# Pooled attention and mixer: full score tiles in two groups of banks, and key blocks of four tiles turned by VectorE alone

## The diff under test

The two `trio` tensors hold a whole tile's scores each, in turn, with one reduction and one exponential for a tile. Of tiles 0 to 3 all nine key blocks are turned by VectorE and moved by DMA; tiles 4 to 8 keep three blocks on TensorE. `stage` and `pT` are laid out so that each row of a transfer is contiguous. There are two buffers of probabilities instead of three. All values matmuls of a pair run in the next pair; the turned output shares its bank with the values. The loads of q, k and v are issued by ScalarE, and GpSimd cuts both queries before both keys.

```diff
-            LATE = 2
-            LATE_KTS = 3 * LATE
+            MOVED_KTS = (NKT, 6)
+            TURNED_FROM = 4
+            TURNED = NQT - TURNED_FROM
...
-            probs = [sb(f"probs{n}", [P, S]) for n in range(3)]
-            pT = [sb(f"pT{w}", [P, NKT, 4, SLOTS[w], BLOCK]) for w in range(2)]
-            stage = [sb(f"stage{w}", [P, LATE_KTS, 4, SLOTS[w], BLOCK]) for w in range(2)]
+            probs = [sb(f"probs{n}", [P, S]) for n in range(2)]
+            pT = [sb(f"pT{w}", [P, 4, NKT, SLOTS[w], BLOCK]) for w in range(2)]
+            stage = [sb(f"stage{w}", [P, 4, MOVED_KTS[w], SLOTS[w], BLOCK]) for w in range(2)]
...
-            ps_late = [trio[n][:, 0:2, 0:C3] for n in range(2)]
-            ps_early, ps_probs = trio[0][:, 2:3, 0:C3], trio[1][:, 2:3, 0:C3]
-            ps_turn, ps_out = solo[1], solo[0]
+            ps_scores = [trio[n][:, :, 0:C3] for n in range(2)]
+            ps_out, ps_probs, ps_halves = solo[0], solo[1][:, 0:C3], solo[1][:, C3:BANK]
...
-            ORDER = [*range(LATE_KTS, NKT), *range(LATE_KTS)]
-            PIECES = [(0, 1), (1, 3), (3, 6), (6, 9)]
-            EARLY_DONE = 1
-            W0_AT = {7: 0, 8: 1}
-            W0_AFTER = {0: 2, 1: 3}
-            W1_AT = {2: 0, 3: 1, 4: 2, 5: 3}
-            COPY_AT = {2: 0, 6: 1}
-            TURN_AT = 6
+            VALUES_AT = {0: (0, 0, 3), 1: (0, 3, 5), 2: (0, 5, 7), 3: (0, 7, 9),
+                         4: (1, 6, 9), 5: (1, 0, 2), 6: (1, 2, 4), 7: (1, 4, 6)}
+            COPY_AT = {3: 0, 7: 1}
+            Q_LOADS_AT, TURN_AT = 3, 8
...
                 def move(i, p, w):
                     if w == 0 and not (isinstance(i, int) and i == 0):
                         sp.wait_ge(out_full, 2 * i - 1)
                     sp.wait_ge(staged, NQT * i + (4, NQT)[w])
                     for a in range(4):
                         for c in range(4):
-                            sp.dma_start(pT[w][c * BLOCK:(c + 1) * BLOCK, 0:LATE_KTS, a, :, :]
-                                         .rearrange("p k s n -> p k (s n)"),
-                                         stage[w][a * BLOCK:(a + 1) * BLOCK, :, c, :, :]
-                                         .rearrange("p k s n -> p k (s n)")).then_inc(moved[w][p], 16)
+                            sp.dma_start(pT[w][c * BLOCK:(c + 1) * BLOCK, a, 0:MOVED_KTS[w], :, :]
+                                         .rearrange("p k s n -> p (k s n)"),
+                                         stage[w][a * BLOCK:(a + 1) * BLOCK, c, :, :, :]
+                                         .rearrange("p k s n -> p (k s n)")).then_inc(moved[w][p], 16)
...
                     if not first:
                         move(i - 1, 1 - p, 1)
                     move(i, p, 0)
-                    if not last:
-                        if not first:
-                            sp.wait_ge(out_full, 2 * i)
-                        for x in range(2):
-                            load_v(x, i + 1, 1 - p)
-                    if not (isinstance(i, int) and i >= PAIRS - 2):
-                        for x in range(2):
-                            sp.wait_ge(k_cut[x], i + 2)
-                            load_k(x, i + 2)
-                            sp.wait_ge(q_added[x], i + 2)
-                            load_q(x, i + 2)
 
                 each_pair(sp, pair)
-                sp.wait_ge(out_full, 2 * PAIRS - 2)
                 move(PAIRS - 1, 1, 1)
...
                     else:
-                        pool.wait_ge(scores_full, 3 * tiles(i, 0))
+                        pool.wait_ge(scores_full, tiles(i, 0))
+                        pool.wait_ge(k_cut[1], i + 1)
                     for x in range(2):
+                        cut_queries(x, i + 1, 1 - p)
+                    for x in range(2):
+                        if x == 1:
+                            pool.wait_ge(k_cut[0], i + 2)
                         cut_keys(x, i + 1, 1 - p)
-                        pool.wait_ge(k_cut[x], i + 2)
-                        cut_queries(x, i + 1, 1 - p)
...
-                def scores(i, p, t, c, begin=False):
+                def scores(i, p, t, begin=False):
 
                     n = tiles(i, t)
-                    if c == 0 and t < 2:
+                    if t < 2:
                         pe.wait_ge(k_cut[t], i + 1)
                         pe.wait_ge(q_cut[t], i + 1)
-                    if c == 0 and not (begin and t < 2):
-                        pe.wait_ge(probs_late, n - 1)
-                    if c == LATE and not (begin and t == 0):
-                        pe.wait_ge(probs_early, n)
+                    if not (begin and t < 2):
+                        pe.wait_ge(probs_done, n - 1)
                     parts = [(x, at, h) for x, at in query_cols(t) for h in range(2)]
-                    for e, (x, at, h) in enumerate(parts):
-                        mm = pe.matmul(chunk_bank(p, t, c), qT[x][p][h][:, at:at + P], kT[x][p][:, c * C3:(c + 1) * C3],
-                                       start=(e == 0), stop=(e == len(parts) - 1))
+                    for c in range(3):
+                        for e, (x, at, h) in enumerate(parts):
+                            mm = pe.matmul(score_banks(p, t)[:, c, :], qT[x][p][h][:, at:at + P],
+                                           kT[x][p][:, c * C3:(c + 1) * C3],
+                                           start=(e == 0), stop=(e == len(parts) - 1))
                     mm.then_inc(scores_full, 1)
 
-                def turn_probs(i, t, c, first):
+                def turn_probs(i, p, t, first):
 
                     n = tiles(i, t)
-                    pe.wait_ge(probs_early, n + 1)
-                    if not (first and t == 0):
-                        pe.wait_ge(pT_done[c], n)
+                    pe.wait_ge(probs_done, n + 1)
+                    if not (first and t == TURNED_FROM):
+                        pe.wait_ge(pT_done, copies(i, t))
+                    if t == TURNED_FROM and not first:
+                        if not (isinstance(i, int) and i == 1):
+                            pe.wait_ge(x_ready, i - 1)
                     for m in range(3):
-                        kt = 3 * c + m
-                        mm = pe.transpose(ps_probs[:, c - LATE, m * P:(m + 1) * P],
-                                          probs[t % 3][:, kt * P:(kt + 1) * P], ident[:, :])
+                        kt = MOVED_KTS[1] + m
+                        mm = pe.transpose(ps_probs[:, m * P:(m + 1) * P], probs[(p + t) % 2][:, kt * P:(kt + 1) * P],
+                                          ident[:, :])
                     mm.then_inc(probs_turned, 1)
...
-                def values(m, p, w, piece):
+                def values(m, p, w, lo, hi):
 
                     i = 2 * m + p
-                    lo, hi = PIECES[piece]
-                    if piece == 0:
+                    opens, closes = (0, MOVED_KTS[1])[w], (NKT, MOVED_KTS[1])[w]
+                    if lo == opens:
                         for x in range(2):
                             pe.wait_ge(v_in[x][p], 16 * (m + 1))
-                        for c in range(LATE, 3):
-                            pe.wait_ge(pT_done[c], tiles(i, (4, NQT)[w]))
-                    for n in range(lo, hi):
-                        kt = ORDER[n]
-                        if kt == 0:
-                            pe.wait_ge(moved[w][p], 256 * (m + 1))
+                        if w == 1:
+                            pe.wait_ge(pT_done, copies(i, NQT))
+                            pe.wait_ge(out_copied, 2 * i + 1)
+                        elif not (isinstance(i, int) and i == 0):
+                            pe.wait_ge(x_whole, i)
+                    if lo == 0:
+                        pe.wait_ge(moved[w][p], 256 * (m + 1))
+                    for kt in range(lo, hi):
+                        begin, end = kt == opens, kt == closes - 1
...
                         ahead = (i, p, t + 1) if t < MID else (i + 1, 1 - p, 0)
                         if not (last and t == MID):
-                            for c in range(3):
-                                scores(*ahead, c, begin=first and t < MID)
-                        for c in range(LATE, 3):
-                            turn_probs(i, t, c, first)
-                        if t in W0_AFTER and not first:
-                            values(m - 1 + p, 1 - p, 0, W0_AFTER[t])
-                        if t in W1_AT and not first:
-                            if W1_AT[t] == 0:
-                                pe.wait_ge(out_copied, 2 * i - 1)
-                            values(m - 1 + p, 1 - p, 1, W1_AT[t])
+                            scores(*ahead, begin=first and t < MID)
+                        if t in VALUES_AT and not first:
+                            values(m - 1 + p, 1 - p, *VALUES_AT[t])
                         if t == TURN_AT and not first:
                             turn_out(i - 1)
-                        if t == TURN_AT + 1 and not first:
+                        if t >= TURNED_FROM:
```

(173 more changed lines are left out.)

26 lines of the change are left out of this document (8 added, 18 removed).

## The program it belongs to

```python
def _attn_ref(q, k, v):                       # (4, 8, 1152, 64) each, fp32
    q_pool = q.reshape(B, H, S // 2, 2, D).mean(axis=3)        # 576 queries
    scores = scale * np.matmul(q_pool, k.transpose(0, 1, 3, 2))  # 576 x 1152
    scores = scores - np.max(scores, axis=-1, keepdims=True)
    attn = np.exp(scores)
    attn = attn / (np.sum(attn, axis=-1, keepdims=True) + 1e-09)
    return np.matmul(attn, v)

def _moe_ref(x, U, V, w_ch1, w_ch2):          # x: (4, 576, 512) from the heads
    xt = x.transpose(0, 2, 1)
    h = xt @ U @ V
    u = x + h.transpose(0, 2, 1)
    return u + np.maximum(u @ w_ch1, 0.0) @ w_ch2   # 512 -> 2048 -> 512
```

## Baseline

| what | before |
|---|---|
| time, median of 3 runs | 940.7 us (938.55 to 941.77) |
| the profiled execution: its time, its span | 940.48 us, 938.7 us |
| granted clock, mean share of full speed | 0.988 |
| attention, 60 to 460 us: PE, DVE, ACT, POOL busy | 370.0, 325.5, 257.1, 262.0 of 400 us |
| the same stretch: DMA busy share, rate | 0.83, 215 GB/s |
| MLP, 520 to 938 us: PE, DVE, ACT busy | 414.7, 92.4, 70.4 of 418 us |
| copy of a turned block group on ScalarE (L459) | 144 times, 491 ns each |
| transfers of half 1 and half 0 (L202) | 256 of 120.0 KB, 256 of 96.0 KB |

### Its profile

One profiled execution on the slowest core, in us unless ns is written; L12 is line 12 of the kernel. 1 busy time (PEld: TensorE's weight loads), 2 busy tenths in 40 slices (PEclk: granted clock), 3 DMA queues, 4 the chain that ended last, 5 costly groups with the idle time before them and its releaser, 6 DMA issues. The chain is left out here.

```text
span 938.7 us, 15391 instructions
## 1 busy us (share of the span) xinstructions
PE 875.1 (93%) x5408; PEld 715.8 (76%) x5408; DVE 486.9 (52%) x831; ACT 385.6 (41%) x911; POOL 344.0 (37%) x209
## 2 busy tenths in 40 slices
PE   4969989999989799898998999999999999999998
PEld 3646767767767577676764789998989998989997
DVE  5948868789878888778852521321221321321111
ACT  4746756666657666666641441111111111111110
POOL 5578466866568665786204651000000000000000
PEclk9989999999999999999999999999999999999999
DMA  6687877899786988889556600000000000000101
GB/s 251 167 206 216 232 220 198 210 243 244 214 223 180 243 230 222 207 202 240 141 134 198 222 1 1 35 1 1 35 1 1 34 0 0 34 0 5 30 1 34
DMA packets 129666, 118.60 MB, mean 126 GB/s; under 512 B 10336, under 2 KB 112736, under 8 KB 129632
## 3 DMA queue, kind: packets, MB, share of 16 engines
q1 hardware_dynamic: 129632, 118.14, 46.5%
HBM read 56.75 MB, written 4.72 MB: 65 GB/s over the span
## 5 line engine op out<-in xcount | busy, mean ns | idle before, releaser
L831 DVE SCALAR_TENSOR_TENSOR hT<-trio,hT 128x384 fp32r<-128x384 f32 x96 | 53.5, 557 | 274.4 <-ACT hT L775 274.4
L354 PE MATMUL solo<-pT,v_keysA 128*64 128x256 f32 x576 | 164.2, 397 | 28.7 <-DMA pT<-stage 27.4
L688 PE MATMUL trio<-w_hi,hT 128*128 128x512 f32 x576 | 179.1, 392 | 0.0
L775 ACT ACTIVATE hT<-trio 128x384 fp32r<-128x384 f32 x96 | 47.3, 492 | 306.2 <-PE trio L677 306.2
L502 DVE TENSOR_REDUCE part_max<-trio 128x1 f32<-128x768 f32 x144 | 136.2, 946 | 69.8 <-PE trio L323 68.8
L354 PE MATMUL solo<-pT,v_keysB 128*64 128x256 f32 x576 | 164.2, 397 | 0.0
L516 DVE STREAM_TRANSPOSE stage<-probs 128x768 f32<-128x768 f32 x144 | 139.9, 971 | 17.4 <-DMA pT<-stage 15.5
L677 PE MATMUL trio<-uT_hi,w_hi 128*128 128x384 f32 x384 | 131.0, 341 | 0.0
L677 PE MATMUL trio<-uT_lo,w_hi 128*128 128x384 f32 x384 | 129.4, 337 | 0.0
L677 PE MATMUL trio<-uT_hi,w_lo 128*128 128x384 f32 x384 | 128.8, 335 | 0.0
L449 ACT ACTIVATE probs<-trio,neg_max 128x768 f32<-128x768 f32 x144 | 128.8, 894 | 0.0
(11 more groups left out here) (83 smaller groups left out, 1476.5 us busy)
## 6 DMA issues: line engine op xcount, KB each, us to landing
pT<-stage SPq DMA_DIRECT2D x256, 120.0 KB, 3.8
pT<-stage SPq DMA_DIRECT2D x256, 96.0 KB, 2.2
q_rawA<-in_q_dram SPq DMA_DIRECT2D x16, 576.0 KB, 7.8
k_rawA<-in_k_dram SPq DMA_DIRECT2D x16, 576.0 KB, 6.8
q_rawB<-in_q_dram SPq DMA_DIRECT2D x16, 576.0 KB, 11.5
k_rawB<-in_k_dram SPq DMA_DIRECT2D x16, 576.0 KB, 9.2
w_raw<-in_moe_w_ch_dram SPq DMA_DIRECT2D x16, 512.0 KB, 9.6
v_keysA<-in_v_dram SPq DMA_DIRECT2D x16, 288.0 KB, 3.0
```

What stands on the lines that cost most here:

```text
L354: mm = pe.matmul(ps_out[x * D:(x + 1) * D, 0:2 * P].rearrange("p (a n) -> p a n", a=4), v_keys[x][p][:, kt, :], pT[w][:, kt, :, s:s + 2, : ...
L688: mm = pe.matmul(ps_acc[:, n, :], hT[:, a, f % 2, n * P:(n + 1) * P], w2[b][:, f, :], start=(f == 0 and e == 0), stop=(f == NF - 1 and e = ...
L775: nc.scalar.activation(hT[:, 0, f % 2, :], ps_h[:, f % 2, 0:C3], ACT.Relu).then_inc(h_hi, 1)
L831: nc.vector.scalar_tensor_tensor(out=hT[:, 1, f % 2, :], in0=ps_h[:, f % 2, 0:C3], scalar=0.0, in1=hT[:, 0, f % 2, :].bitcast(F32), op0=AL ...
```

## Measured

Slower: a run takes 4.7% more time than it did.

The changed kernel took 984.71 us (median of 4 runs, 978.45 to 987.45), the kernel before 939.62 us in the same comparison: a ratio of 1.047, 95% interval 1.0409 to 1.0531. The forecast was 907 us; the kernel became slower.

A forecast was written before the change was run, and what follows sets the result against it. The prediction took a loop of scores, maxima, exponentials and freed banks as the bound; its terms gave about 28.0 us a pair, 1.5 to 2.7 us less, times 16 pairs 25 to 43 us: 907 us, range 882 to 930.

The forecast's parts named there:

- Step 1, what bounds the kernel: Attention part: no engine full; a loop of scores, maxima, exponentials and freed banks bounds a tile, 3.28 us; transfers add waits.
- the sum: Attention, per pair: four tiles about 2.7 us, five about 2.6 us, plus 1.1, 1.7 and 1.5 us: about 28.0 us.
- Step 2, the loads on ScalarE: ScalarE's queue in attention: six loads a pair, about 0.4 us each to issue, 1.5 us of it not hidden.
- Step 3, the engines' terms: Attention tiles: reduction of 1152 about 1.35 us, exponentials about 1.21 us, VectorE turn on four tiles about 1.4 us.
- The 2.7 us at the better end of its gain: Attention part: predicted saving of 1.5 to 2.7 us a pair, times 16 pairs 25 to 43 us.
- Step 4, the way to a slower end: ScalarE's queue adds up everything in series, two probability buffers: 3.4 us a tile, about 955 us; chance of slower 0.10.
- More bytes: Transfers between `stage` and `pT`: a pair moves 4.3 MB instead of 3.5 MB, in longer rows.

## Review

### Why the prediction was wrong

**The main cause.** The loads of q, k and v were moved from SyncE's queue to ScalarE's, and with that to another time. A pair of heads has two rounds of 16 transfers, which carry the blocks that VectorE has turned from its buffer `stage` to `pT`, where TensorE reads them: those of tiles 0 to 3 (half 0) and those of tiles 4 to 8 (half 1). Before, SyncE issued the loads between the two rounds: in one pair of the trace the first started at 216.5 us, 6.8 us before half 1. Now ScalarE issues v and k within a microsecond of the start of half 1, and q 10 us later, and the loads run on the same transfer engines beside half 1. In the profiled pair it took 22 us (211.85 to 234.0 us) until VectorE, which has to write into the same `stage` at tile 4 of the next pair, could go on; it stood still for 8.6 us. Over 60 to 460 us these waits were 68.5 us on VectorE and 55.5 us on TensorE, where the kernel before has 15.3 and 25.2 us. With the loop's loads put back into SyncE's queue, and so off ScalarE, the changed kernel took 922.4 us and not 984.7 us. With the loads alone moved to ScalarE (and GpSimd's order that goes with it), the kernel before took 1026.9 us and not 942.3 us.

The Trainium skill, page "DMA: Bandwidth & Descriptors", section "Issuing engines are not separate DMA queues", says that transfers issued by different engines "will ultimately run on the same 16 DMA engines and interleave with each other". The trace agrees: the median transfer of half 1 landed after 6.7 us beside full loads and after 2.7 us where the loads were cut to 16 of 128 rows.

**Step 1, what bounds the kernel.** The prediction named a loop of scores, maxima and exponentials. That loop was there, but so was a second path: turn, transfer, `stage` free again. It was seen (25.2 us of waits before the values matmuls), but only as a wait that the transfers add. Here the step failed: the sum had no term for this path, and the 5.7 us a pair that VectorE lost on it are more than all that the change saved (2.6 us: a pair took 29.2 us before and 26.6 us in the changed kernel with loads of 16 rows, where VectorE did not wait for transfers).

**Step 2, the loads on ScalarE.** They were priced by the time that ScalarE needs to issue them, about 0.4 us each and 1.5 us a pair that is not hidden. Measured were 0.34 to 0.39 us each, a gap of 2.2 us for four, and 1.2 us a pair that VectorE waited after it. The price was about right, but it is the small one. What counted is what the loads do once they are issued, and beside which transfers. With the issues kept and 16 of 128 rows loaded, the kernel took 901.5 us.

**Step 3, the engines' terms.** These held one by one. One maximum was put at 1.35 us and took 1.34 us; one exponential at 1.21 us and took 1.22 us; the turn of nine blocks at 1.4 us and took 1.37 us. The sum of 28.0 us a pair is also what the changed kernel takes with its loads in SyncE's queue (448.2 us of attention in 16 pairs), but that agreement is partly luck: this run has no issues on ScalarE, for which the sum held 1.5 us, and still 2.5 us a pair of VectorE's waits for transfers, for which it held nothing. The case that the sum describes, issues on ScalarE and no such waits, is nearest to the run with loads of 16 rows: 26.6 us a pair, so the sum was about 1.4 us too large there.

By itself the sum gives about 916 us (29.5 less 28.0 us, 16 times, off 940.7 us). The 2.7 us at the better end of its gain has no working, and 907 us is the middle of the two ends. With the loads in SyncE's queue, the new banks, the single operations and the turns by VectorE are a gain of about 2.4% (1.9 to 3.0%), which the place of the loads turned into a loss of 4.7%.

**Step 4, the way to a slower end.** The prediction saw ScalarE adding up everything in series, with transfers already busy 0.83 of the time. ScalarE was not the place: it was busy 174.9 of 400 us after, 257.1 us before, and with the same queue on ScalarE but loads of 16 rows the kernel took 901.5 us.

**More bytes.** The change moves 0.79 MB a pair more. That was not the main cause: with these bytes left out the kernel took 970.7 to 990.0 us. The equal rates of both kernels, 215 and 217 GB/s, hide two different things: after, a burst at nearly full share from 212 to 240 us and next to nothing from 240 to 248 us; before, no stretch of 2 us between 216 and 262 us has a share (the last number but one) under 0.56:

```profile
236.00:238.00 2.00, 1.75 (x24) 1.15 (x24) 1.97 (x4) 1.13 (x4) 1.92 (x2) 1.00 0.56 129
```

With the loads back in SyncE's queue the same bytes went at 249 GB/s.

**What stays open.** Queue and time of the loads changed together: loads that ScalarE issues as early as SyncE did were not run. How much of the loss is ScalarE's pause of 2.2 us a pair was not measured by itself. Moving the loads back takes it away too, and VectorE's waits for the exponential after it, 1.2 us a pair, went with it; the kernel that kept the pause took 901.5 us. Which load costs what was not run apart either: v and k start with half 1, while q and, from 224.3 us, the transfers of half 0 run beside its second half. What the lower clock of TensorE adds is not known. With the loads in SyncE's queue, VectorE still waits 35.5 of 400 us for `stage`, at a DMA busy share of 0.94, and the loads cost some 21 us or more even there (922.4 against 901.5 us with loads of 16 rows).

### What to carry to other kernels

When a load is given to another queue, ask when it will start there, which transfers it will then run beside, and who waits for those: in SyncE's queue these loads started 4 to 7 us ahead of the transfers that were needed first, in ScalarE's together with them and 10 us into them. A mean busy share says neither when the transfers run nor who waits for them; cut one period of the loop into stretches of a few us, and look for the stretch where transfers are full and engines idle, and the one where it is the other way round. When a buffer is emptied by transfers and filled again by an engine, that round belongs into the sum as a path of its own.

### What the runs showed of the hardware

- While the engines waited, TensorE's granted clock went from 2.4 GHz to half, 1.2 GHz. In the changed kernel TensorE's last work ended at 226.5 us; the clock was 0.56 of full speed in 228 to 232 us and 0.50 in 232 to 236 us, though TensorE worked again from 234 us, 0.66 in 236 to 240 us and 1.00 from there. A values matmul of 256 columns took 0.63 us at 235.11 us and 0.38 us at 223.69 us, at full clock. So a wait also slowed the work behind it; over 60 to 460 us the mean clock was 0.91, against 0.98 before and 0.97 with the loads back in SyncE's queue.
- Issuing a transfer took SyncE about as long with 32 long rows as with 192 short ones: medians of 593 ns (changed kernel) and 610 ns (before). Sixteen of them are 9.5 us of queue time.
